# Value loads of two heads in one transfer, and the odd late blocks' score runs issued in turn for both row halves

## The chip, the cores and the metric

The kernel runs on one core of a Trainium2 chip. The metric is the device time of one execution in microseconds (us). Before the change three runs took 473.28 to 474.96 us, with the median at 474.31.

The core has five engines with a queue of their own: PE (TensorE, matmuls; PEld is its weight load), DVE (VectorE), ACT (ScalarE), POOL (GpSimd) and SP (SyncE). In this kernel SP alone issues the DMAs. Engines wait for each other by counting semaphores.

## The reference, cut to what matters

```python
# q, k, v: (2, 8, 768, 64) float32; n_sink 4, window 128
scores = q @ k^T / sqrt(64)
keep = (key < n_sink) | (0 <= row - key < window)
a = softmax(where(keep, scores, -1e9))
x = (a @ v), heads laid side by side          # (1536, 512)
x = relu(x @ w_in)**2 @ w_out                 # 512 -> 2048 -> 512
h = x @ w2_in                                 # 512 -> 1024
out = layer_norm(h * softmax(h)) * g_ln @ w2_out
```

All of it is float32. The change touches the attention alone (the first three lines behind the shapes, and the product with v).

## The kernel before, in words

The 16 heads are worked on as 8 pairs `p`; the two heads of a pair are called `u` and lie on the lower and the upper 64 partitions of `q_sb` and `k_sb`. A head has six blocks `i` of 128 query rows. Blocks 0 and 1 take 128 and 256 keys. The late blocks 2 to 5 take, for each half `h` of 64 rows, a band of 208 keys: the window (its own block and the part of the block before that it reaches) and 16 columns for the sinks. In `k_sb` the blocks lie in twos with the sinks' keys behind them, so that an even late block finds its 208 keys of a half in one run; an odd one finds them in three, of 128, 16 and 64 columns for the first half and of 64, 16 and 128 for the second (`key_runs`).

`score_group(p, k)` on PE issues the scores of a group of blocks: group 0 is blocks 0 and 1, group 1 blocks 2 and 3, group 2 blocks 4 and 5. A matmul has 64 rows of one head's q as its weights and one run of keys as its columns; by `u` it reads the lower or the upper half of the array's rows, by `h` it writes the lower or the upper half of the partitions, so (u, h) are the four quarters of the array. The trace has two passes for each of these float32 matmuls. L1444 to L1452 (loop over h, then over runs, then over u) set the order.

From there a block goes through DVE (`mask_group`, L1004: mask and row maximum), ACT (`exp_block`, L647), DVE (`invert`), POOL (L585: scale by the row's sum), PE (`turn_units`, L1468: transposes), ACT and DVE (`copy_turned`, L656 and L1023, one half each) and PE (`weigh`, L1515: times v). What is written out by hand in `banded_attention` of each engine is the order: PE does for pair p and m = 0, 1, 2 the transposes of group m, then the product with v of the group before, then the scores of the group four steps ahead. DVE splits the first weights of the next stage (L1110, `w_in_lo`) behind pair 5, when ACT has rounded them (L693).

`weigh` reads v from two tiles. `v_sb` holds the six blocks of both heads as they are. `v_mix` holds for each late block the keys of a half's band that lie in other blocks, put together with the sinks; its index e is 0 or 1 for the two halves. `load_v(p)` on SP fills both: one DMA of v_sb per head (L443), and per head two pieces of rows (L449 and L450) and two of sinks (L448 and L451) into v_mix. That is ten DMAs, each adding 16 to `v_in[b]`; PE waits in `weigh` for `V_LOADS` of them. SP's order is: the first q and k, q and k of pair 1, V of pairs 0 and 1, the gain; then a branch on the kind of mask; then for each later pair its q and k (L437 and L438, waiting for the scores of the pair before), its V (waiting for the sum of two pairs before) and, with some pairs, a piece of the next stage's weights (L474 and L475).

Behind the attention PE runs the two dense stages (L1573, L1591, L1641, L1615, L1667), each operand in a high and a low part.

Of the kernel before, what the change touches and what calls it, by code (L numbers as in the profile page):

```python
# [8 lines left out]
P = 128  # L9
NBH = BATCH * HEADS  # L10
PAIRS = NBH // 2
QB = SEQ // P
SINK_CAP = 16
# [7 lines left out]
HQ = P // 2  # L21
ROW_BAND = P + HQ + SINK_CAP
TAIL = ROW_BAND - P
# [32 lines left out]
def build(nc, q_t, k_t, v, limits_in_dram, w1_in, w1_out, w2_in, w2_out, g_ln, out):  # L56
# [50 lines left out]
    v_sb = att.take("v_sb", [P, 2, 2, QB, HEAD_DIM])  # L107
    keep_sinks = att.take("keep_sinks", [P, SINK_CAP])
    v_mix = att.take("v_mix", [P, 2, 2, 2, LATE, HEAD_DIM])
# [35 lines left out]
    at = mlp1.at  # L145
# [152 lines left out]
    def score_bank(g, u):  # L298

        return S_BANK + 2 * u + g % 2  # L300

    def sem(name):
        return nc.alloc_semaphore(name)
# [4 lines left out]
    v_in = [sem("v_in_even"), sem("v_in_odd")]  # L308
# [10 lines left out]
    mix_zero = sem("mix_zero")  # L319
# [80 lines left out]
    def wait(eng, semaphore, count):  # L400

        if isinstance(count, int) and count <= 0:
            return
        eng.wait_ge(semaphore, count)

    QK_LOADS = 2
    V_LOADS = 2 + 2 * 4
    WARM_UPS = 6

    def wait_projected(eng, n):  # L410
# [18 lines left out]
    with block as block:  # L429

        @block.sync
        def _(sp):
# [6 lines left out]

            def load_v(p):  # L440
                b = p % 2
                for u in range(2):
                    sp.dma_start(v_sb[:, b, u, :, :], v[2 * p + u, :, 0:QB, :]).then_inc(v_in[b], 16)  # L443
                if p < 2:
                    sp.wait_ge(mix_zero, 1)
                for u in range(2):
                    sinks = v[2 * p + u, 0:SINK_ROWS, QB, :].rearrange("(i s) d -> s i d", i=LATE)
                    sp.dma_start(v_mix[P - TAIL:HQ, b, u, 0, :, :], sinks).then_inc(v_in[b], 16)  # L448
                    sp.dma_start(v_mix[HQ:P, b, u, 0, :, :], v[2 * p + u, 0:HQ, 2:QB, :]).then_inc(v_in[b], 16)  # L449
                    sp.dma_start(v_mix[0:HQ, b, u, 1, :, :], v[2 * p + u, HQ:P, 1:QB - 1, :]).then_inc(v_in[b], 16)  # L450
                    sp.dma_start(v_mix[HQ:TAIL, b, u, 1, :, :], sinks).then_inc(v_in[b], 16)  # L451

            def load_first_qk():

# [7 lines left out]
            load_first_qk()  # L462
            load_qk(1)
            load_v(0)
            load_v(1)
            sp.dma_start(gain[:, :], g_ln).then_inc(gain_in, 16)

# [9 lines left out]
            def banded_loads():  # L477

                sp.wait_ge(scores_done, NP)
                load_qk(2)  # L480
                for p in range(2, PAIRS):
                    if p < LAST:
                        sp.wait_ge(scores_done, NP * p)
                        load_qk(p + 1)
                    sp.wait_ge(pv_done, 2 * (p - 1))
                    load_v(p)
                    if p in W1_AT:
                        load_w1(W1_AT[p])
                for part in range(len(W1_AT) + 1, W1_EARLY + 1):
                    load_w1(part)  # L490
# [57 lines left out]
        def _(pool):  # L548
# [8 lines left out]
                               base=0, pattern=[[-1, P]], channel_multiplier=1).then_inc(pool_const, 1)  # L557

            pool.wait_ge(pool_const, 4)
            pool.memset(v_mix[:, :, :, :, :, :].rearrange("p b u e i d -> p (b u e i d)"), 0.0).then_inc(mix_zero, 1)  # L560

            def band_mask(mask, kept):

# [394 lines left out]
        def _(dve):  # L958
# [266 lines left out]
            def e_sum(q, n):  # L1225

                prod, part, _, _ = SUM_OF[n]
                if n == 2:
                    dve.wait_ge(e_snap_done, SNAPS * (q + 1))
                    first = e_snap(3)  # L1230
                else:
                    dve.wait_ge(e_prod, NPROD * q + prod + 1)
                    dve.wait_ge(e_snap_done, SNAPS * q + part + 1)
                    first = ps[:, E_BANK[q % 2][prod], :]
                dve.tensor_tensor(e_snap(E_HOME[n]), first, e_snap(part), ALU.add).then_inc(e_sum_done, 1)  # L1235
# [192 lines left out]
        def _(pe):  # L1428
# [3 lines left out]
            def score_group(p, k):  # L1432

                b = p % 2
                for n in GROUPS[k]:
                    g = NP * p + n
                    if g == 0:
                        pe.wait_ge(qk_first, 16 * QK_LOADS)
                    if n == (1 if p == 0 else 0):
                        pe.wait_ge(qk_in[b], 16 * QK_LOADS * (p // 2 + 1))  # L1440
                    if g >= 2:
                        pe.wait_ge(masked, QB * ((g - 2) // NP) + PIECES[(g - 2) % NP][-1] + 1)
                    for i in PIECES[n]:
                        for h in range(2):  # L1444
                            for at, key, size in key_runs(i, h):
                                start = BAND_AT[i] - BAND_AT[PIECES[n][0]] + at
                                for u in range(2):
                                    rows = slice(HEAD_DIM * u, HEAD_DIM * (u + 1))
                                    keys = k_sb[rows, b, :, :].rearrange("d g k -> d (g k)")
                                    last = mm(ps[HQ * h:HQ * (h + 1), score_bank(g, u), start:start + size],  # L1450
                                              q_sb[rows, b, i * P + HQ * h:i * P + HQ * (h + 1)], keys[:, key:key + size],
                                              start=True, stop=True)  # L1452
                    last.then_inc(scores_done, 1)

            def key_runs(i, h):

                if i < 2:
                    return [(0, 0, BAND_WIDTH[i])]
                pair = BAND * ((i - 1) // 2)
                if i % 2 == 0:  # L1460
                    return [(0, pair + P + HQ * h, ROW_BAND)]
                prev = P - HQ * h
                return [(0, pair + HQ * h, prev), (prev, pair + 2 * P, SINK_CAP), (prev + SINK_CAP, pair + P, ROW_BAND - SINK_CAP - prev)]

            def turn(c, h, columns):

# [25 lines left out]
            def weigh(p, m):  # L1492

                b = p % 2
                if m == 0:
                    pe.wait_ge(v_in[b], 16 * V_LOADS * (p // 2 + 1))
                    wait(pe, x_lo_done, 2 * p - 1)
                if m == 2:
                    wait(pe, x_lo_done, 2 * p)
                pe.wait_ge(pt_low, NG * p + m + 1)  # L1500
                pe.wait_ge(pt_high, NG * p + m + 1)
                own = lambda j: lambda u: v_sb[:, b, u, j, :]
                mix = lambda e, i: lambda u: v_mix[:, b, u, e, i - 2, :]
                i = 2 * m
                if m == 0:
                    parts = [(own(0), 0, 0, 0, 2 * P), (own(1), 2, 0, P, P)]
                else:
                    parts = [(own(i - 1), 3, 1, 0, HQ), (own(i), 0, 0, HQ, P), (own(i + 1), 3, 0, 3 * HQ, HQ),
                             (mix(0, i), 1, 1, 0, HQ), (mix(1, i), 1, 0, HQ, HQ), (mix(0, i + 1), 2, 1, P, HQ), (mix(1, i + 1), 2, 0, 3 * HQ, HQ)]
                for n, (values, k, s, at, size) in enumerate(parts):  # L1510
                    col = P * i + at
                    for u in range(2):
                        chunk = (3 if m == 0 else 4) * u + k
                        moving = pt_sb[:, m, :, :, :].rearrange("p c s q -> p (c s q)")[:, P * chunk + HQ * s:P * chunk + HQ * s + size]
                        last = mm(ps[HEAD_DIM * u:HEAD_DIM * (u + 1), X_BANK + col // XW, col % XW:col % XW + size], values(u), moving,  # L1515
                                  start=(m != 1 and n == 0), stop=(m > 0 and n == len(parts) - 1), skip_group_check=True)
                if m > 0:
                    last.then_inc(pv_done, 1)
# [22 lines left out]
            def general_block(pp, b, u, i):  # L1541
# [10 lines left out]
                last.then_inc(gen_turned, 1)  # L1552
                pe.wait_ge(v_in[b], 16 * V_LOADS * (pp + 1))
                pe.wait_ge(gen_pt_done, n + 1)
# [233 lines left out]
```

## Time and profile before

| | |
|---|---|
| three runs, median (lowest to highest) | 474.31 us (473.28 to 474.96) |
| the profiled execution | 471.6 us |
| its span, first to last instruction | 469.8 us |
| PE busy | 456.6 us (97%) |
| DVE busy | 325.8 us (69%) |
| ACT busy | 293.2 us (62%) |
| POOL busy | 86.4 us (18%) |
| scores, L1450 | 640 passes, 31.1 us |
| V loads, v_sb | 16 of 192 KB |
| V loads, v_mix | 32 of 64 KB, 32 of 16 KB |

The busy share of an engine is a mean over stages. In the attention PE, ACT and DVE are all near full, and small waits pass from one to the other; later PE is nearly alone. A pass of a matmul is shown with its latency, so neighbouring passes overlap in the trace, and a stretch is read from one group's start to the next one's.

### The profile page before, as it was taken

To read this page: it belongs to the slowest core of one execution; us is meant where nothing else is said; L and a number is where in the kernel's file an instruction comes from. 1 tells how busy PE (TensorE), PEld (TensorE's weight loads), DVE (VectorE), ACT (ScalarE), POOL (GpSimd) and SP (SyncE) were. 2 spreads that over 40 slices of the span, in tenths; PEclk is the share of its full clock that TensorE was granted. 3 is DMA by queue.
4 is the path that set the end of the run, shared out by engine and by line. 5 is a ranking of instruction groups with operands and counts; after the bars stand their busy time and mean duration, and the time that the engine had idled before them with its cause. 6 is when DMAs were issued, how large, how long until landed. Compare 5 with 4: busy or idle time off the path is not lost.

```text
span 469.8 us, 8577 instructions
## 1 busy us (share of the span) xinstructions
PE 456.6 (97%) x3250; PEld 373.8 (80%) x3250; DVE 325.8 (69%) x790; ACT 293.2 (62%) x624; POOL 86.4 (18%) x95
## 2 busy tenths in 40 slices
PE   6899989999999999999999999999999999999997
PEld 4688767888888878888888888888887888888885
DVE  6798875546687667665866558997669595857471
ACT  3899986556675556766667578764374746545441
POOL 4756554013441000000000200134203030000000
PEclk9999999999999999999999999999999999999999
DMA  6557566563001101011010162330000101000011
GB/s 218 182 160 256 174 231 201 191 227 122 1 0 45 45 0 46 23 46 45 23 46 22 46 221 70 114 90 23 0 0 1 45 1 45 24 23 24 23 46 45
DMA packets 20218, 36.94 MB, mean 79 GB/s; under 512 B 4944, under 2 KB 9296, under 8 KB 20048
## 3 DMA queue, kind: packets, MB, share of 16 engines
q1 hardware_dynamic: 20176, 36.39, 23.7%
q8 instruction: 25, 0.41, 0.4%
q14 instruction: 17, 0.14, 0.1%
HBM read 33.23 MB, written 3.15 MB: 77 GB/s over the span
## 4 chain that ended last, share of the span: by engine, by line
PE 88%; SPq 3%; DVE 3%; ACT 3%; issue 1%; DMA 1%
PE ps L1591 28%; PE ps L1641 16%; PE ps L1667 13%; PE ps L1615 10%; PE ps L1573 9%; PE ps L1450 4%; PE ps L1515 4%; PE ps L1468 3%; PE ps L1650 2%; DMA k_sb<-in_k_t 1%; ACT probs L647 1%; SPq L450 1%; DVE expo L1362 1%; SPq L451 1%; DVE y_lo_even L1154 0%
## 5 line engine op out<-in xcount | busy, mean ns | idle before, releaser
L1591 PE MATMUL ps<-act_hi,w_out_hi 128*128 128x512 f32 x192 | 74.7, 389 | 0.0
L1591 PE MATMUL ps<-act_hi,w_out_lo 128*128 128x512 f32 x192 | 74.7, 389 | 0.0
L1591 PE MATMUL ps<-act_lo,w_out_hi 128*128 128x512 f32 x192 | 74.7, 389 | 0.0
L647 ACT ACTIVATE probs<-probs,neg_max 128x208 f32<-128x208 f32 (+2 forms) x96 | 43.2, 454 | 7.4 <-DVE neg_max L1004 7.4
L585 POOL TENSOR_TENSOR probs<-probs,row_inv 128x416 f32<-128x416 f32 (+2 forms) x48 | 40.5, 865 | 29.1 <-DVE row_inv L1017 29.1
L793 ACT ACTIVATE e_snaps_home<-e_snaps_home 128x512 f32<-128x512 f32 x32 | 20.1, 628 | 35.4 <-DVE e_snaps_home L1235 35.4
L1591 PEld LDWEIGHTS ps<-act_hi,w_out_hi 128*128 128x128 f32 x192 | 36.0, 188 | 7.5
L1591 PEld LDWEIGHTS ps<-act_lo,w_out_hi 128*128 128x128 f32 x192 | 36.0, 188 | 7.5
L1591 PEld LDWEIGHTS ps<-act_hi,w_out_lo 128*128 128x128 f32 x192 | 36.0, 188 | 7.5
L1667 PE MATMUL ps<-w_out_hi,ln_hi 128*128 128x512 f32 x96 | 38.3, 399 | 0.1
L1667 PE MATMUL ps<-w_out_hi,ln_lo_sb 128*128 128x512 f32 x96 | 37.5, 391 | 0.0
L1667 PE MATMUL ps<-w_out_lo,ln_hi 128*128 128x512 f32 x96 | 37.4, 389 | 0.0
L1450 PE MATMUL ps<-k_sb,q_sb 64*64 64x128 f32 (+4 forms) x640 | 31.1, 302 | 5.5 <-DMA k_sb<-in_k_t 2.5
L1450 PEld LDWEIGHTS ps<-k_sb,q_sb 64*64 64x64 f32 x640 | 21.2, 145 | 11.7 <-DVE neg_max L1004 4.2
L898 ACT ACTIVATE expo<-neg_h,ff_negmax 128x1024 f32<-128x1024 f32 x12 | 13.8, 1153 | 24.0 <-DVE ff_negmax L1347 24.0
L1340 DVE CUSTOM_DVE_ANT_0 neg_h<-ps,snaps 128x512 f32<-128x512 f32 x18 | 12.2, 684 | 21.1 <-PE ps L1615 21.1
L1119 DVE CAST act_hi<-act_sq 128x512 fp32r<-128x512 f32 x16 | 6.8, 428 | 28.2 <-ACT act_sq L707 25.3
L613 POOL TENSOR_TENSOR w_out_lo<-w_out_raw,w_out_hi 128x512 fp32r<-128x512 f32 x8 | 17.3, 2158 | 47.4 <-ACT w_out_hi L750 47.4
L1573 PE MATMUL ps<-x_hi,w_in_hi 128*128 128x512 f32 x64 | 25.2, 394 | 0.0
L1573 PE MATMUL ps<-x_lo,w_in_hi 128*128 128x512 f32 x64 | 24.9, 390 | 0.0
L1573 PE MATMUL ps<-x_hi,w_in_lo 128*128 128x512 f32 x64 | 24.9, 389 | 0.0
L702 ACT ACTIVATE ps<-ps 128x512 f32<-128x512 f32 x16 | 9.3, 582 | 23.4 <-PE ps L1573 23.4
(190 smaller groups left out, 1153.5 us busy)
## 6 DMA issues: line engine op xcount, KB each, us to landing
w_out_ring<-in_w_out SPq DMA_DIRECT2D x32, 256.0 KB, 2.7
w_in_raw<-in_w_in SPq DMA_DIRECT2D x12, 512.0 KB, 3.7
w_out_raw<-in_w_out SPq DMA_DIRECT2D x8, 512.0 KB, 4.6
v_sb<-in_v SPq DMA_DIRECT2D x16, 192.0 KB, 2.9
out<-out_sb SPq DMA_DIRECT2D x12, 256.0 KB, 2.0
k_sb<-in_k_t SPq DMA_DIRECT2D x7, 408.0 KB, 5.8
q_sb<-in_q_t SPq DMA_DIRECT2D x7, 384.0 KB, 3.9
v_mix<-in_v SPq DMA_DIRECT2D x32, 64.0 KB, 2.6
```

Source lines behind the costliest of these rows:

```text
L585: pool.tensor_tensor(rows, rows, inv, ALU.mult).then_inc(probs_ready, 1)
L613: pool.tensor_tensor(w2_out_lo[:, f, :], w2_out_raw[:, f, :], w2_out_hi[:, f, :], ALU.subtract).then_inc(w2_ready, 1)
L647: last = nc.scalar.activation(probs[:, b, u, cols], probs[:, b, u, cols], ACT.Exp, scale=-1.0, bias=neg_max[:, b, u, i:i + 1], accum_out=r ...
L793: nc.scalar.activation(part, part, ACT.Relu).then_inc(e_relu_done, 1)
L1450: last = mm(ps[HQ * h:HQ * (h + 1), score_bank(g, u), start:start + size], q_sb[rows, b, i * P + HQ * h:i * P + HQ * (h + 1)], keys[:, key ...
L1468: return nc.tensor.transpose(ps[:, PT_BANK + h, HQ * c:HQ * (c + 1)], columns[half, :], identity[half, half])
L1515: last = mm(ps[HEAD_DIM * u:HEAD_DIM * (u + 1), X_BANK + col // XW, col % XW:col % XW + size], values(u), moving, start=(m != 1 and n == 0 ...
L1573: last = mm(ps[:, H_BANK + u, :], w[:, u, c, :], x[:, c, t * TILE1:(t + 1) * TILE1], start=(c == 0 and m == 0), stop=(c == DC - 1 and m == 2))
L1591: last = mm(ps[:, Y_BANK[t] + c, :], w[slot][:, c * P:(c + 1) * P], a[slot], start=(first and m == 0), stop=(final and m == 2), skip_group ...
L1615: last = mm(ps[:, PROD_BANK[n], :], y[:, c, :], w[:, c, :], start=(FRESH[n] and c == 0 and m == 0), stop=(c == 1 and m == 2), skip_group_c ...
L1641: last = mm(ps[:, E_BANK[q % 2][n], :], w[:, c, :], x[:, c, :], start=(FRESH[n] and c == 0 and m == 0), stop=(c == 1 and m == 2), skip_gro ...
L1667: last = mm(ps[:, O_BANK + u, :], a, w[:, f, :], start=(f == 0 and m == 0), stop=(f == FC2 - 1 and m == 2))
```

## The change

In `load_v` the two heads of a pair go in one DMA each: v_sb as one of 128 partitions x 2 x 384 elements, the two row pieces of v_mix as 64 x 2 x 256 each. For that the tile v_mix is turned so that the half e stands before the head u. The sinks keep a DMA for each head and half and now come last. `V_LOADS` goes from 10 to 7.

In `score_group` the loop takes the runs of both halves in turn: first run of h = 0 (both heads), first run of h = 1, second run, and so on. `key_runs` hands out the second half's runs of an odd late block from the back, so that 128 meets 128, 16 meets 16 and 64 meets 64.

```diff
-    V_LOADS = 2 + 2 * 4
+    V_LOADS = 1 + 2 + 2 * 2
...
             def load_v(p):
                 b = p % 2
-                for u in range(2):
-                    sp.dma_start(v_sb[:, b, u, :, :], v[2 * p + u, :, 0:QB, :]).then_inc(v_in[b], 16)
+                both = v[2 * p:2 * p + 2, :, :, :].rearrange("a p c d -> p a c d")
+                sp.dma_start(v_sb[:, b, :, :, :], both[:, :, 0:QB, :]).then_inc(v_in[b], 16)
                 if p < 2:
                     sp.wait_ge(mix_zero, 1)
+                sp.dma_start(v_mix[HQ:P, b, 0, :, :, :], both[0:HQ, :, 2:QB, :]).then_inc(v_in[b], 16)
+                sp.dma_start(v_mix[0:HQ, b, 1, :, :, :], both[HQ:P, :, 1:QB - 1, :]).then_inc(v_in[b], 16)
                 for u in range(2):
                     sinks = v[2 * p + u, 0:SINK_ROWS, QB, :].rearrange("(i s) d -> s i d", i=LATE)
-                    sp.dma_start(v_mix[P - TAIL:HQ, b, u, 0, :, :], sinks).then_inc(v_in[b], 16)
-                    sp.dma_start(v_mix[HQ:P, b, u, 0, :, :], v[2 * p + u, 0:HQ, 2:QB, :]).then_inc(v_in[b], 16)
-                    sp.dma_start(v_mix[0:HQ, b, u, 1, :, :], v[2 * p + u, HQ:P, 1:QB - 1, :]).then_inc(v_in[b], 16)
-                    sp.dma_start(v_mix[HQ:TAIL, b, u, 1, :, :], sinks).then_inc(v_in[b], 16)
+                    sp.dma_start(v_mix[P - TAIL:HQ, b, 0, u, :, :], sinks).then_inc(v_in[b], 16)
+                    sp.dma_start(v_mix[HQ:TAIL, b, 1, u, :, :], sinks).then_inc(v_in[b], 16)
...
-                        for h in range(2):
-                            for at, key, size in key_runs(i, h):
+                        for runs in zip(key_runs(i, 0), key_runs(i, 1)):
+                            for h, (at, key, size) in enumerate(runs):
...
-                return [(0, pair + HQ * h, prev), (prev, pair + 2 * P, SINK_CAP), (prev + SINK_CAP, pair + P, ROW_BAND - SINK_CAP - prev)]
+                runs = [(0, pair + HQ * h, prev), (prev, pair + 2 * P, SINK_CAP), (prev + SINK_CAP, pair + P, ROW_BAND - SINK_CAP - prev)]
+                return runs if h == 0 else runs[::-1]
...
-                mix = lambda e, i: lambda u: v_mix[:, b, u, e, i - 2, :]
+                mix = lambda e, i: lambda u: v_mix[:, b, e, u, i - 2, :]
```

PE's queue, from the transposes of pair 0's first group (L1468) over the scores of pair 1's blocks 2 and 3; 64x208, 64x128 and so on are the rows of q and the columns of a run, ps is PSUM:

```order
-L1468 MATMUL ps<-identity,probs 128x64 x12
+L1469 MATMUL ps<-identity,probs 128x64 x12
 L1450 MATMUL ps<-k_sb,q_sb 64x208 x4
-L1450 MATMUL ps<-k_sb,q_sb 64x128 x2
-L1450 MATMUL ps<-k_sb,q_sb 64x16 x2
+L1450 MATMUL ps<-k_sb,q_sb 64x128 x4
+L1450 MATMUL ps<-k_sb,q_sb 64x16 x4
 L1450 MATMUL ps<-k_sb,q_sb 64x64 x4
-L1450 MATMUL ps<-k_sb,q_sb 64x16 x2
-L1450 MATMUL ps<-k_sb,q_sb 64x128 x2
```

The second half's 128 and 16 have moved up to the first half's; the two 64s were neighbours already, and the even block's four matmuls (64x208) stand as before.

SP's queue before, from the V load of pair 0 (in_v is v in memory; the rows from L448 to L451 stand once for each head):

```order
L443 DMA v_sb<-in_v 128x384 x2
L448 DMA v_mix<-in_v 16x4x64
L449 DMA v_mix<-in_v 64x256
L450 DMA v_mix<-in_v 64x256
L451 DMA v_mix<-in_v 16x4x64
```

And after, the same load:

```order
L443 DMA v_sb<-in_v 128x2x384
L446 DMA v_mix<-in_v 64x2x256
L447 DMA v_mix<-in_v 64x2x256
L450 DMA v_mix<-in_v 16x4x64
L451 DMA v_mix<-in_v 16x4x64
```

Here only the two sink rows (L450 and L451) stand twice. What follows in SP's queue, the V load of pair 1, the branch and the q and k of pair 2, stands three issues further up for each V load ahead of it.

## Rows read from the trace of the kernel before

**Rows 1.** The page, part 1: busy time and share of the span.

```profile
PE 456.6 (97%) x3250; PEld 373.8 (80%) x3250; DVE 325.8 (69%) x790; ACT 293.2 (62%) x624; POOL 86.4 (18%) x95
```

**Rows 2.** Busy time by window: stretch, us; PE, PEld, DVE, ACT, POOL; granted clock; DMA.

```profile
84.00:160.00 76.00, 76.00 (x336) 62.87 (x336) 50.22 (x77) 47.25 (x82) 17.27 (x8) 1.00 0.27 94
```

**Rows 3.** The chain of waits, 0 to 45 us: start, us, what.

```profile
4.04 0.43 SPq L443
...
15.43 0.60 SPq L451
...
17.86 4.07 DMA k_sb<-in_k_t
...
21.97 0.88 PE ps L1450 x16
```

**Rows 4.** Timeline of PE: start, us, instruction, count, idle time before it and its end.

```profile
21.97 0.88 PE L1450 MATMUL ps<-k_sb,q_sb 64*64 64x128 f32 x16 [0.92 <-DMA k_sb<-in_k_t]
...
64.50 0.88 PE L1450 MATMUL ps<-k_sb,q_sb 64*64 64x128 f32 x16 [1.61 <-DMA k_sb<-in_k_t]
```

**Rows 5.** The chain of waits again, 60 to 70 us.

```profile
61.86 0.60 ACT pt_sb L656
...
67.75 0.95 PE ps L1450 x19
```

**Rows 6.** Busy time by window; then ACT's waits, 21 to 62.2 us: us, times, longest.

```profile
21.97:62.00 40.03, 39.59 (x918) 31.91 (x920) 34.06 (x173) 36.78 (x141) 23.79 (x29) 1.00 0.65 216
...
ACT pt_sb L656 <- PE ps L1468: 2.9, 8, 0.5
ACT x_hi L661 <- PE ps L1515: 0.2, 1, 0.2
```

**Rows 7.** PE: windows; timeline; groups (mean ns) in 32.38:32.5, 33.42:33.6, 32.38:33.61.

```profile
32.38:32.79 0.41, 0.41 (x13) 1.00 0.86 257
32.79:33.62 0.83, 0.83 (x30) 1.00 0.98 385
38.01:38.82 0.81, 0.81 (x20) 1.00 0.37 94
...
32.38 0.41 PE L1450 MATMUL ps<-k_sb,q_sb 64*64 64x208 f32 x4
...
L1450 PE MATMUL ps<-k_sb,q_sb 64*64 64x208 f32 x4 | 0.4, 387 | 0.0
...
L1450 PE MATMUL ps<-k_sb,q_sb 64*64 64x128 f32 x4 | 0.4, 284 | 0.0
L1450 PE MATMUL ps<-k_sb,q_sb 64*64 64x16 f32 x1 | 0.2, 206 | 0.0
...
L1450 PE MATMUL ps<-k_sb,q_sb 64*64 64x128 f32 x8 | 0.8, 276 | 0.0
...
L1450 PE MATMUL ps<-k_sb,q_sb 64*64 64x16 f32 x8 | 0.4, 192 | 0.0
```

**Rows 8.** The chain of waits, 70 to 84 us.

```profile
70.64 1.23 PE ps L1450 x27
```

**Rows 9.** PE's groups, 8.9:13.3; DVE's waits, 6:21; POOL's timeline.

```profile
L1450 PE MATMUL ps<-k_sb,q_sb 64*64 64x128 f32 x24 | 3.1, 435 | 0.7 <-DVE neg_max L1004 0.6
...
DVE probs L1004 <- PE ps L1450: 3.0, 3, 1.1
...
11.76 1.61 POOL L585 TENSOR_TENSOR probs<-probs,row_inv 128x256 f32<-128x256 f32 x2 [3.68 <-DVE row_inv L1017]
```

**Rows 10.** Timeline of SP, the prologue: start, us, issue.

```profile
3.09 0.43 SPq L437 DMA_DIRECT2D q_sb<-in_q_t  x1
...
9.77 0.91 SPq L443 DMA_DIRECT2D v_sb<-in_v  x2
...
11.20 0.47 SPq L449 DMA_DIRECT2D v_mix<-in_v  x1
11.71 0.60 SPq L450 DMA_DIRECT2D v_mix<-in_v  x1
```

More of the change, by code:

```diff
@@ L559, in _ @@
             pool.wait_ge(pool_const, 4)
-            pool.memset(v_mix[:, :, :, :, :, :].rearrange("p b u e i d -> p (b u e i d)"), 0.0).then_inc(mix_zero, 1)
+            pool.memset(v_mix[:, :, :, :, :, :].rearrange("p b e u i d -> p (b e u i d)"), 0.0).then_inc(mix_zero, 1)
             def band_mask(mask, kept):
```

## The prediction

> **What bounds the kernel now.** I read the page first: TensorE (PE) is busy 97% of the span [rows 1], so time can be won where PE waits, or where it works without being full. The change touches the attention alone, the first 84 us. Behind it PE is busy without a gap, 76.00 of 76.00 us up to 160 us [rows 2]: whatever the attention ends earlier, the work behind it starts earlier, and I count that through to the end.
>
> Inside the attention I read the chain of waits. Up to 17.86 us it is SP's queue, one DMA issue after another: the two V loads take it from 4.04 to 16.03 us, then come the branch and the q and k of pair 2, and that k lands 4.07 us after its issue at 17.86 [rows 3]. PE stood 0.92 us for it before 21.97 [rows 4]. From there the chain is PE's work up to 61.86 us, then ScalarE (ACT) and VectorE (DVE) up to 67.75, where PE comes in again [rows 5]. In the 40.03 us from 21.97 to 62.00 PE is busy 39.59, ACT 36.78, DVE 34.06, GpSimd 23.79 [rows 6]. ACT is next in line, 3.25 us behind.
>
> **The score runs.** An odd late block (3 and 5 of each pair) has two row halves, each with runs of 128, 16 and 64 columns. Before, one half goes through its three runs and then the other; after, the two 128s stand next to each other, then the 16s, then the 64s. The matmuls are the same in number and size. What do neighbouring halves cost? An even late block has its four matmuls of 208 columns (two heads, two halves) side by side, and takes 0.41 us from its first start to the next block's. Its first four passes take 387 ns each and all four end within 0.41 us, so they start within 0.02 us of each other [rows 7]: the four quarters of the array work at once. The odd block has the same 208 columns per half and takes 0.83 us, up to the transposes behind it [rows 7]. From 33.42 to 33.60 what is left is the last half's 128 run, four passes and one of 16, and by the order of the program the first half's 128 stands alone in the same way at the block's start; the short runs of both halves lie next to each other in between. By the even block's rate a 128 run costs 0.41 x 128 / 208 = 0.25 us, whether one half or both are in it. Two of them make 0.50, and 0.33 of the 0.83 is left for the short runs and the turn to the transposes, which costs some 0.05 (blocks 0 and 1, 384 columns, take 0.81 up to the transposes, [rows 7], where the even block's rate gives 0.76). The change takes away one of the two lonely 128 runs: I take **0.25 us** per odd block. The lower bound is 0; the upper is 0.83 - 0.41 = 0.42, an odd block as dense as the even one, which the short runs will not allow (192 ns for a pass of 16 columns against 276 for one of 128, [rows 7]). The even block is the nearer row for the big runs, hence a choice above the middle.
>
> On the path lie the ten odd blocks between 21.97 and 61.86 (pairs 2 to 6): 10 x 0.25 = 2.5 us of PE. One more lies behind: block 5 of pair 7, in the PE piece at 70.64 [rows 8], 0.25 us. Block 3 of pair 7 comes at 67.75 and gains nothing, since what follows it on PE, the transposes of pair 6, waits for DVE's copy in any order. The four blocks of pairs 0 and 1 lie before 21 us. There a 128-column pass takes 435 ns where it takes 276 later, so TensorE runs nearer 1.2 than 2.4 GHz up to 13.3 us, whatever the column of the granted clock says, and DVE stands 3.0 us for PE in three waits [rows 9]. At that level a block saves up to 0.25 x 435 / 276 = 0.39, so the four save at most 2 x 0.39 + 2 x 0.25 = 1.3 us, and at least 0, if GpSimd's scaling (first group at 11.76 us, 1.61 us, [rows 9]) and not PE decides when the first transposes start. I take 0.7, the middle, since DVE's waits for PE feed that scaling too.
>
> **The V loads.** Ten issues per pair become seven; bytes are the same, and the count that PE waits for follows. Removed per pair: one load of v_sb (0.91 us for two, so 0.45), one of the kind of L449 (0.47) and one of the kind of L450 (0.60) [rows 10], with the gaps of 0.04 behind them: 1.6 us. The pieces that remain are larger, but the issue of a 384 KB q takes SP 0.43 us, no more than one of the 192 KB loads of v_sb [rows 10], so size doesn't set it; bounds 0 and 1.6 per pair, I take 1.6. For the first two pairs that is 3.2 us of SP, so k of pair 2 lands at about 18.7 instead of 21.93. PE asks for it at 21.05 now, and at 20.35 with the 0.7 above: the **0.92 us** go whole (bounds 0 and 0.92). In later pairs SP saves 1.6 us and PE no more than 0.5, so the loads come no later against PE than now. The one other wait for k, 1.61 us before 64.50 (pair 7, [rows 4]), is not on the chain, which runs from ACT at 61.86 over the split of the first weights to PE at 67.75 [rows 5]: nothing is counted for it. Sinks last within a V load, the turned layout of v_mix and GpSimd's zero fill over the same bytes change no form that an engine reads or writes; they cost nothing, and SP's issues hide the order.
>
> The Trainium skill speaks against this part: "DMA: Bandwidth & Descriptors", section "Issuing engines are not separate DMA queues", calls the sequencer's time to start a DMA usually small relative to the DMA itself. By that the 0.92 would be 0 and the sum 0.92 smaller. The rows disagree here: issues alone hold the chain for the first 17.86 us [rows 3].
>
> **The cover.** From 21 us on ACT must follow. Its waits for PE in that stretch are 2.9 us in eight pieces for the transposes and 0.2 for a sum [rows 6]: beyond what the start gives it, ACT can move up by 3.1 us and no more. PE would win 0.92 + 2.5 = 3.4. I count 3.1; what ACT lacks then is late next.
>
> **Sum.** 0.7 (start) + 3.1 (k wait and score blocks up to 61.86) + 0.25 (pair 7) = 4.05 us. The profiled execution took 471.6 us, 469.8 of it span, so it would take 467.55. The runs shown have their median at 474.31, 2.7 above the profiled one; I keep that difference: 474.31 - 4.05 = **470.3 us**.
>
> **Rivals.**
> 1. *ACT takes the bound early.* Its idle pieces lie in fixed places, 0.5 us at the longest [rows 6]; where PE's gain comes behind them, ACT keeps its lag. With half of the 3.1 and half of the start: 0.35 + 1.55 + 0.25 = 2.15 us, 472.2. For it: 36.78 of 40.03 us busy. Against: the eight waits are spread over the stretch as the score blocks are. Chance 0.25.
> 2. *Only the loads work.* The runs change places but the odd block stays near 0.83 us, because its time lies in the number of passes and not in which quarters they use. Then 0.92 remains, 473.4. For it: a pass of 16 columns takes 192 ns, one of eight times the columns 276 [rows 7]. Against: the four passes within 0.02 us. Chance 0.10. The Trainium skill has a rule of that kind ("TensorE: Matmul & The Clock Gate", section "Wait — 56ns, not 53.3ns?": start to start of matmuls never below about 25 ns). By it the block's 24 passes need an estimated 0.60 us, it would save 0.13 at most, and the sum would be about 2.7. The four passes within 0.02 us don't show that floor [rows 7].
> 3. *It doesn't do what it says on SP*: a merged issue takes as long as the pair did. Then 0.7 + 2.5 + 0.25 = 3.45 us, 470.9; that lies within the forecast's own range and gets no chance of its own.
> 4. *Slower.* The short runs of the two halves don't overlap when equal ones come together, for instance because the weights of both halves are swapped in the same moment at every pass. Now 16 and 64 of one half lie beside 64 and 16 of the other in some 0.28 us (0.33 less the turn); in turn they would take 0.56, and if the 128s then take what they take now, every odd block loses 0.28: the ten, one in pair 7 and one at the start make 3.4, less 0.92, so 476.8. It decides from the point where a short pass can't start beside its neighbour half's. Against: the even block's quarters do, though with 208 columns [rows 7]. Chance 0.07.
> 5. *More than forecast.* 0.42 saved per odd block and 1.3 at the start: ACT still caps the middle at 3.1, so 1.3 + 3.1 + 0.42 = 4.8, 469.5. Chance 0.08.
>
> **How the numbers follow.** Forecast (3.2 to 4.6 us won, 469.7 to 471.1) 0.50, rival 1 0.25, rival 2 0.10, rival 4 0.07, rival 5 0.08. The likeliest is 470.3. The range takes rival 5 with some room for the runs' own spread, and rival 2: 469.0 to 473.4; outside are the slower case and a few of the ends. A measurement tells about 0.3% (1.4 us) from no change. Faster by more: the forecast, rival 5 and most of rival 1, 0.80. Within: rival 2 and the weak end of rival 1, 0.13. Slower: 0.07.
>
> **What would show it.** In the profile after: an odd block of about 0.58 us, and a PE piece of late scores of about 0.98 instead of 1.23; no wait for k before pair 2's scores; k of pair 2 issued at about 14.7 instead of 17.86; ACT's waits for transposes between 22 and 58 us nearly gone; the PE piece of pair 7's last scores at about 66.8 instead of 70.64. It would be wrong if the odd block stays above 0.75, if ACT's waits stay while PE begins to wait for ACT's copies, or if SP's merged issues take over 0.9 us each.

## The result and the profile after

The changed kernel takes 467.87 us (median of 6 runs, 466.89 to 470.3), the kernel before, with the runs beside it counted in, 473.79 us (6 runs, 471.32 to 474.96). The ratio is 0.9889, with a 95% interval of 0.9858 to 0.992. The kernel is faster by 5.9 us; the forecast was 4.05 us, and the time lies 1.1 us below the range. Of 61 further runs of the kernel before, made beside the experiments, one (573.71 us at a granted clock of 0.756) counts only in the median of 473.13 below and nowhere else.

The profiled execution of the changed kernel took 469.49 us, 467.7 of it span. Against the profiled execution of before (471.6) that is 2.1 us only. The two pages' executions thus lie on different sides of their medians, and that is part of what follows.

The page first, PE's share and the group of the score passes:

```profile
PE 453.2 (97%) x3250; PEld 371.1 (79%) x3250; DVE 325.1 (70%) x790; ACT 293.0 (63%) x624; POOL 86.5 (18%) x95
...
L1450 PE MATMUL ps<-k_sb,q_sb 64*64 64x128 f32 (+4 forms) x640 | 26.8, 302 | 4.5 <-DMA k_sb<-in_k_t 1.9
```

The same 640 passes keep PE busy 26.8 us instead of 31.1. A wait for k is still named as what ended most of the idle time there.

Busy time by window. The first row is one whole pair, from the late scores of one pair to those of the next; the second and third are the even and the odd late block of one piece. The columns are those of [rows 2]: stretch, us; PE, PEld, DVE, ACT, POOL; clock; DMA.

```profile
22.26:29.96 7.70, 7.54 (x192) 6.24 (x188) 6.84 (x36) 7.67 (x30) 5.07 (x6) 1.00 0.58 181
24.89:25.30 0.41, 0.41 (x11) 0.36 (x13) 0.38 (x3) 0.41 (x3) 0.07 (x1) 1.00 0.63 151
25.30:25.86 0.56, 0.56 (x30) 0.49 (x22) 0.56 (x2) 0.56 (x3) 0.56 (x2) 1.00 0.72 197
```

The odd block takes 0.56 us where it took 0.83 [rows 7]. The row for one whole pair of the kernel before, with the same 192 matmuls, 30 ACT instructions and 36 DVE instructions, is this:

```profile
32.38:40.40 8.02, 8.02 (x192) 6.52 (x188) 6.93 (x36) 7.67 (x30) 5.06 (x6) 1.00 0.65 199
```

These two rows are the main reading of this case. Before, a pair lasts 8.02 us, and PE is busy for all of them. After, PE is busy for 7.54, but a pair lasts 7.70, and ACT is busy 7.67 of those. PE's busy time fell by 0.48 us per pair, and the pair became shorter by 0.32: then ACT was full.

PE's timeline after (start, us, instruction, count, and in brackets the idle time before it and what ended it):

```profile
19.87 0.88 PE L1450 MATMUL ps<-k_sb,q_sb 64*64 64x128 f32 x16
...
22.26 1.03 PE L1450 MATMUL ps<-k_sb,q_sb 64*64 64x208 f32 x32
...
44.44 0.88 PE L1450 MATMUL ps<-k_sb,q_sb 64*64 64x128 f32 x16 [1.40 <-DMA k_sb<-in_k_t]
...
47.38 0.38 PE L1516 MATMUL ps<-pt_sb,v_sb 128*64 128x128 f32 x4 [1.06 <-issue]
...
61.53 0.88 PE L1450 MATMUL ps<-k_sb,q_sb 64*64 64x128 f32 x16 [0.47 <-DMA k_sb<-in_k_t]
...
64.24 0.38 PE L1516 MATMUL ps<-pt_sb,v_sb 128*64 128x128 f32 x4 [0.83 <-issue]
...
75.76 0.50 PE L1574 MATMUL ps<-x_hi,w_in_hi 128*128 128x512 f32 x1
```

Pair 2's first scores start at 19.87 without a wait, 2.10 us earlier than in [rows 4]. Pair 5's would start at 43.04, 2.98 earlier than before (46.02), but now wait 1.40 us for their k. The last row is the first matmul of the dense stage; in the profile of before it starts at 77.84. From it to the end of the span all thirteen traces of this case have 391.9 us, to a tenth. So everything that differs between two of these executions lies ahead of that matmul, and its start can stand for the time.

SP's queue in the prologue:

```profile
4.03 0.43 SPq L443 DMA_DIRECT2D v_sb<-in_v  x1
4.51 0.96 SPq L446 DMA_DIRECT2D v_mix<-in_v  x1
5.51 0.67 SPq L447 DMA_DIRECT2D v_mix<-in_v  x1
...
12.13 0.43 SPq L466 DMA_DIRECT2D gain<-in_g_ln  x1
...
13.95 1.19 SPq L438 DMA_DIRECT2D k_sb<-in_k_t  x1
```

The two V loads end at 12.10 instead of 16.03 [rows 3], and k of pair 2 is issued 3.91 us earlier.

The chain of waits, pieces between 33 and 66 us:

```profile
34.61 0.43 SPq L474
...
35.08 1.27 SPq L475
...
36.87 7.53 DMA k_sb<-in_k_t
...
44.44 0.88 PE ps L1450 x16
...
46.32 1.06 issue
...
49.93 0.60 ACT pt_sb L656
50.53 1.80 ACT probs L647 x8
...
65.92 0.68 PE ps L1450 x23
```

Where before the chain was PE's work up to 61.86 [rows 5], it now runs through SP and the k of pair 5, and from 49.93 on through ACT.

### The profile page after: what moved, and what is told of

Its sections match the earlier page's. It is cut to its first block, busy times and chain, and to the rows that moved or that the text cites. A ratio compares the mean times of both kernels' runs of the same rounds, so it can differ in the third digit from the quotient of the medians.

```text
span 467.7 us, 8553 instructions
## 1 busy us (share of the span) xinstructions
PE 453.2 (97%) x3250; PEld 371.1 (79%) x3250; DVE 325.1 (70%) x790; ACT 293.0 (63%) x624; POOL 86.5 (18%) x95
## 4 chain that ended last, share of the span: by engine, by line
PE 85%; ACT 5%; DVE 4%; issue 2%; DMA 2%; SPq 1%; POOL 0%; POOLq 0%
PE ps L1592 28%; PE ps L1642 16%; PE ps L1668 13%; PE ps L1616 10%; PE ps L1574 9%; PE ps L1450 3%; ACT probs L647 3%; PE ps L1516 2%; PE ps L1651 2%; PE ps L1469 2%; DMA k_sb<-in_k_t 2%; ACT pt_sb L656 1%; DVE expo L1362 1%; DVE probs L1004 1%; DVE y_lo_even L1154 0%
## 5 line engine op out<-in xcount | busy, mean ns | idle before, releaser
L1450 PE MATMUL ps<-k_sb,q_sb 64*64 64x128 f32 (+4 forms) x640 | 26.8, 302 | 4.5 <-DMA k_sb<-in_k_t 1.9
L1450 PEld LDWEIGHTS ps<-k_sb,q_sb 64*64 64x64 f32 x640 | 18.1, 145 | 10.7 <-DVE neg_max L1004 3.8
```

## The experiments

The times, with the start of the first dense matmul in each one's profiled execution. Three batches were run, each beside its own runs of the kernel before (medians 472.92, 473.13 and 472.49).

| kernel | us, median (lowest to highest) | ratio to before, 95% interval | dense stage starts |
|---|---|---|---|
| before, unchanged, run as an experiment | 473.63 (471.63 to 478.61) | 1.0018 [0.9989, 1.0048] | 78.05 |
| changed, run again | 468.75 (468.04 to 471.43) | 0.9919 [0.9888, 0.9951] | 74.81 |
| loads merged alone | 470.86 (469.67 to 472.58) | 0.9962 [0.9944, 0.9979] | 76.31 |
| scores in turn alone | 475.68 (473.1 to 477.74) | 1.005 [1.0019, 1.0081] | 83.86 |
| scores in turn, V of pair 1 later | 470.85 (467.82 to 472.43) | 0.9949 [0.9928, 0.9969] | 74.09 |
| changed, lengths not matched | 469.74 (467.95 to 472.2) | 0.9919 [0.9889, 0.995] | 78.45 |
| changed, weight pieces later | 469.14 (467.02 to 470.42) | 0.9922 [0.9893, 0.9951] | 73.29 |
| scores alone, pair 3's q and k held | 476.72, one run | | 83.00 |
| before, V of pair 1 later | 471.78 (469.63 to 475.83) | 0.9981 [0.9947, 1.0015] | 75.86 |
| changed, V of pair 1 and weights later | 468.11 (466.96 to 469.42) | 0.9891 [0.9842, 0.9941] | 74.97 |
| scores alone, again | 474.8, one run | | 81.04 |

**Both kernels once more.** No edit: how far do the two repeat?

> The changed kernel once more, to see another of its executions in a profile. Theory A and B: ratio 0.986 to 0.992. If the profiled execution was an unlucky one (469.49 against a median of 467.87), its wait of 1.40 us for k of pair 5 and PE's stalls of 1.06 and 0.83 us within a product with v are smaller here; if they belong to the kernel they stand in the same places with the same size, within 0.3 us.

> The kernel before once more, to see another of its executions in a profile. Ratio 1.000 within 0.3%. Theory B: an execution of 474 us shows waits of PE for k or stalls of PE in the attention that are 2 us or more above the 2.5 us for k of the execution of 471.6 us. Theory A: the difference between executions lies elsewhere (behind 84 us or ahead of the first scores).

The changed kernel gives 0.9919, the kernel before 1.0018. The medians of this batch are 4.2 us apart (472.92 and 468.75), the first measurement had 5.9: the intervals overlap, and the size lies between. The changed kernel's timeline of PE shows pair 5's wait again, within the 0.3 us that the expectation allows:

```profile
44.19 0.88 PE L1450 MATMUL ps<-k_sb,q_sb 64*64 64x128 f32 x16 [1.15 <-DMA k_sb<-in_k_t]
```

The other stalls of the page don't come back in this size: the one behind pair 5's k is 0.37 instead of 1.06 us, the one of 0.83 is gone, and pair 7 waits for no k, though PE stands 1.75 us for DVE a little later. In the second execution of before, the chain of waits has a piece that the first had not:

```profile
58.36 7.22 DMA k_sb<-in_k_t
...
65.63 0.88 PE ps L1450 x16
```

Here it is pair 7's k that sets the end; PE stood 2.54 us for it. In the execution of the page that wait was 1.61 [rows 4] and lay beside the chain. The two executions differ by 0.21 us at the dense stage, and 0.23 of that stands already at pair 2's scores (22.20 against 21.97); so the longer wait cost next to nothing. With 471.8 us this is a short execution like the first, and what the expectation asks of one of 474 us stays unanswered.

**The loads alone.** The score loops as before, the V loads as in the change.

```diff
+                both = v[2 * p:2 * p + 2, :, :, :].rearrange("a p c d -> p a c d")
+                sp.dma_start(v_sb[:, b, :, :, :], both[:, :, 0:QB, :]).then_inc(v_in[b], 16)
...
     for h in range(2):
         for at, key, size in key_runs(i, h):
```

> The V loads merged, the scores' order as before. Theory A (the sum by terms, with the start and the score blocks as the larger part): the wait of 0.92 us for k of pair 2 goes and little else, so 0.9 to 1.2 us faster than before, ratio about 0.998; odd late block still 0.83 us. Theory B (the runs before lose most to late loads, more in the usual execution than in the profiled one): 3 us or more faster, ratio 0.994 or less, and no wait for k of over 0.3 us left in the profile.

2.1 us faster, between what the two theories say. Timeline of PE:

```profile
20.97 0.88 PE L1450 MATMUL ps<-k_sb,q_sb 64*64 64x128 f32 x16
...
62.47 0.88 PE L1450 MATMUL ps<-k_sb,q_sb 64*64 64x128 f32 x16 [1.12 <-DMA k_sb<-in_k_t]
```

Pair 2 waits no longer, which was forecast at 0.92 and is worth 1.00 here (20.97 after 21.97). The other 1.1 us of the medians are not in that place. Pair 7's wait is 0.49 us shorter than on the page of before, and the dense stage starts 1.53 earlier.

**The scores alone.** The V loads as before, the loops as in the change.

```diff
     for runs in zip(key_runs(i, 0), key_runs(i, 1)):
         for h, (at, key, size) in enumerate(runs):
...
-                sp.dma_start(v_sb[:, b, :, :, :], both[:, :, 0:QB, :]).then_inc(v_in[b], 16)
+                for u in range(2):
+                    sp.dma_start(v_sb[:, b, u, :, :], v[2 * p + u, :, 0:QB, :]).then_inc(v_in[b], 16)
```

> The score runs in turn, the V loads as before. Theory A: odd late block about 0.57 us as in the changed kernel, gain 2.5 to 3.5 us, ratio 0.993 to 0.995. Theory B: PE reaches its waits for k and v earlier and stands there longer, so at most 2 us faster, ratio 0.996 or more, with waits for k of over 2 us in sum in the profile.

This half of the change alone makes the kernel slower, 1.005 with an interval clear of 1. The odd blocks are as fast as in the changed kernel (pieces of 1.03 us). What it costs is seen on PE:

```profile
24.98 1.56 PE L1450 MATMUL ps<-k_sb,q_sb 64*64 64x128 f32 x16 [5.04 <-DMA k_sb<-in_k_t]
...
52.42 0.88 PE L1450 MATMUL ps<-k_sb,q_sb 64*64 64x128 f32 x16 [2.25 <-DMA k_sb<-in_k_t]
```

PE asks for pair 2's k at 19.94 us, 1.1 earlier than before, but SP still issues it only at 18.55, behind the V loads, and it takes 6.38 us to land instead of 4.07 [rows 3]. Then the wait costs a second time. Busy time and granted clock by window:

```profile
22.00:23.00 1.00, 0.00 (x0) 0.00 (x0) 0.00 (x0) 0.00 (x0) 0.00 (x0) 1.00 0.95 335
23.00:24.00 1.00, 0.00 (x0) 0.00 (x0) 0.00 (x0) 0.00 (x0) 0.00 (x0) 0.63 0.90 363
24.00:25.00 1.00, 0.02 (x4) 0.02 (x4) 0.00 (x0) 0.00 (x0) 0.00 (x0) 0.50 0.16 64
25.00:26.00 1.00, 1.00 (x16) 0.71 (x16) 0.00 (x0) 0.00 (x0) 0.00 (x0) 0.50 0.06 26
```

While PE stands, the granted clock falls to 0.50, the lower of its two levels (1.2 instead of 2.4 GHz), and the first scores behind the wait take 1.56 us where they take 0.88.

**The scores alone, again, and with the next pair held back.** The first has no edit. In the second the q and k of pair 3, which in the experiment above went out right behind those of pair 2 and shared the DMA engines with them, wait for pair 2's first scores.

```diff
-                        sp.wait_ge(scores_done, NP * p)
+                        sp.wait_ge(scores_done, NP * p + (1 if p == 2 else 0))
```

> The kernel with the scores in turn alone, looked at a second time. Theory S (the long wait for k of pair 2 belongs to this order of issues): PE waits 3.5 us or more for k at the first scores of pair 2, at 23 to 25.5 us, and that piece takes over 1.2 us instead of 0.88. Theory F (a single disturbed transfer made it): the wait there is 0.5 to 2 us and the piece takes 0.88 us.

> Scores in turn, V loads as before, and the q and k of pair 3 held until the first scores of pair 2 are done. Theory S (k of pair 2 is late there because the q and k of pair 3 share the DMA engines with it): k lands 4.1 to 4.6 us after its issue and PE waits 2 to 3 us. Theory F (a fetch of instructions on one DMA engine holds up that engine's share of k): 6 us or more after its issue, PE waits 4 us or more, and TensorE's granted clock falls behind the wait.

In the repetition the wait before pair 2 is 3.24 us and that k lands 5.15 us after its issue. 3.24 is short of the 3.5 named, but the piece behind it takes 1.56 us, two more waits of 1.99 and 2.25 follow, and the time is above before's again: the effect is no single accident. With pair 3 held back, the chain of waits has:

```profile
17.94 5.42 DMA k_sb<-in_k_t
...
23.41 1.56 PE ps L1450 x16
```

5.42 us lie between the two numbers; PE's wait is 3.47 us. The next pair's transfers are not the main reason why this k takes over 5 us where before's took 4.07.

The kept traces tell more of that reason. The landing of a q and its k is counted by 32 increments of one semaphore, 16 for each load. In these three runs all but the last one or two of the 32 are there at 22.28, 22.02 and 21.86 us (the first run, its repetition, pair 3 held), 3.7 to 4.1 us after k's issue; the last comes at 24.93, 23.12 and 23.36, and PE waits for it. With pair 3 held the DMA engines are all but still by then, with a busy share of 0.02 from 22 to 23 us. One 16 KB packet of the queue that the profile calls "instruction" runs from 21.34 to 22.34, and the last packet of k starts at 22.32, as it ends. In the other two runs such a packet also falls inside the load (19.75 to 22.04 and 20.09 to 21.38). In before there is one too, from 20.96; there the last increment is 0.5 us behind the one ahead of it. This fits theory F, that one share of k stands behind a fetch of instructions, though not the 6 us it names. No run takes the fetch away, so it is read from times and not shown by an experiment.

**The place in SP's queue.** The scores in turn and ten V issues, but the V of pair 1 behind the q and k of pair 2; then the same move in the kernel before.

```diff
             load_v(0)
-            load_v(1)
...
                 load_qk(2)
+                load_v(1)
```

> Scores in turn, V loads in ten issues as before, but those of pair 1 stand behind the q and k of pair 2 in SP's queue. Theory Q (the scores in turn alone are slower because SP's queue brings k of pair 2 too late, and the merged loads help by their place ahead of it): k of pair 2 issued by 14 us and no wait of PE for it, time within 0.4% of the changed kernel, ratio 0.988 to 0.994. Theory N (the number of V issues in every later pair counts too): a wait for k or v of over 1 us stands elsewhere and the ratio is 0.996 or more.

> The kernel before with its old order of scores and its ten V issues per pair; only the V issues of pair 1 are moved behind the q and k loads of pair 2. Theory P (the loads' gain is the place in SP's queue ahead of k of pair 2): k of pair 2 is asked for before 14 us instead of 17.86, PE's first scores of pair 2 show no wait for k, and the time falls by as much as with the merged loads, 1.6 to 2.6 us below the kernel before. Theory N (the smaller number of issues matters in every pair, since V of each pair stands ahead of q and k of the next): the wait at pair 2 goes as well, but later waits for k stay as before, and the time falls by 1.0 us or less.

With the scores in turn this move alone turns 1.005 into 0.9949. k of pair 2 is issued at 12.51 and PE doesn't wait for it. So the loss of the scores alone came from the place of that k. The ratio lies between what the two theories say: it stays behind the changed kernel, though its profiled execution is a short one (467.82 us); in the timeline it has a wait that the changed kernel has at 0.47 us only:

```profile
62.05 0.88 PE L1451 MATMUL ps<-k_sb,q_sb 64*64 64x128 f32 x16 [2.74 <-DMA k_sb<-in_k_t]
```

In the kernel before the move takes away the wait at pair 2 and gives 0.9981, an interval of 0.9947 to 1.0015; pair 7 waits 2.08 us. By its median (0.7 us faster) that is what theory N says: seven issues instead of ten are worth something in the later pairs too. But the interval reaches into theory P's range and overlaps with that of the merged loads, so the split of the loads' 2.1 us into place and number isn't settled.

**The lengths not matched.** The changed kernel, with the second half's runs of an odd block from the front: 128 beside 64, 16 beside 16.

```diff
-                return runs if h == 0 else runs[::-1]
+                return runs
```

> The changed kernel with the second half's runs in their old order, so that 128 stands beside 64, 16 beside 16 and 64 beside 128. Theory M (the lengths matter, since a run waits for its own quarter only): odd block longer by some 0.1 us, the piece of late scores 1.06 to 1.10 us instead of 0.96, 0.3 to 1.0 us slower than the changed kernel. Rival (only the neighbourhood of the halves counts): 0.96 as in the changed kernel, same time.

PE's timeline:

```profile
24.95 1.07 PE L1450 MATMUL ps<-k_sb,q_sb 64*64 64x208 f32 x32
...
46.92 0.38 PE L1515 MATMUL ps<-pt_sb,v_sb 128*64 128x128 f32 x4 [1.89 <-issue]
```

The piece takes 1.07 us against 1.03 with the lengths matched and 1.30 before. Nearly all of the gain comes from the turn between the halves; matching the lengths gives 0.04 us per piece, and its 0.9919 can't be told from the changed kernel's. The profiled execution is a long one (472.2) because of the second row: the product with v stood 1.89 us for something that the profile doesn't name. The granted clock then fell to 0.50 from 49 to 51 us, and pair 5 took 11.24 us where an undisturbed pair of this kernel takes 7.74: 3.50 more, of which the stall itself is 1.89.

**The waits for k taken out.** First, the weight pieces go out one pair later and behind the q and k instead of ahead of them; then, in the last kernel, the V of pair 1 is moved as above as well.

```diff
-W1_AT = {3: 1, 5: 2}
+W1_AT = {4: 1, 6: 2}
...
-                    sp.wait_ge(pv_done, 2 * (p - 1))
-                    load_v(p)
                     if p in W1_AT:
                         load_w1(W1_AT[p])
+                    sp.wait_ge(pv_done, 2 * (p - 1))
+                    load_v(p)
```

> The changed kernel with the two early pieces of the next stage's weights behind the q and k of pairs 5 and 7 instead of ahead of them. Theory Q: the wait of 1.40 us for k of pair 5 and that for pair 7 go, 1 to 2 us faster than the changed kernel, ratio 0.983 to 0.990. Rival (ACT holds the rate there): PE's waits for k become waits for ACT, same time within 0.3%.

> The changed kernel, with the V issues of pair 1 behind q and k of pair 2, and with the W1 pieces one pair later and ahead of the wait for the old V buffer. Theory A (ACT and the stalls of PE bound the stage once k is there): PE shows no wait for k, the ACT copies and the unexplained stalls take it up, and the time is that of the changed kernel within 0.7 us. Theory K (each wait for k still costs its length): the two waits of the changed kernel, 1.40 and 0.47 us, come back, and the time is 1.3 to 1.9 us below the changed kernel, a ratio to the kernel before of 0.985 to 0.988.

In the first, pair 5's k is issued at 34.65 and lands in 4.5 us instead of 7.53, and PE waits for no k at all. This shows that the weight pieces ahead of it made the new wait: they held up both its issue and its transfer. Its profiled execution starts the dense stage earliest of all, at 73.29, and still the median isn't below the changed kernel's: 0.9922 against 0.9889 and 0.9919, the time that the rival names. But not by the rival's wait: instead of a wait for ACT, its trace has a stall of 1.40 us in a product with v. The last kernel has no wait for k from pair 2 on either, and 468.11 us, 0.9891. PE's waits there, from 15 to 85 us:

```profile
PE ps L1517 <- issue: 1.5, 2, 0.8
PE ps L1470 <- issue: 1.3, 5, 0.7
PE ps L1470 <- ACT pt_sb L657: 1.2, 1, 1.2
PE ps L1451 <- DVE neg_max L1005: 0.8, 1, 0.8
```

The waits for k are gone, and theory A holds: the time is that of the changed kernel. One reason is seen at the end of the attention of this last kernel. PE is idle in pieces between 60 and 66 us, and then its timeline has this row:

```profile
66.77 1.82 PE L1451 MATMUL ps<-k_sb,q_sb 64*64 64x208 f32 x32
```

The piece takes 1.82 us instead of 1.03, at a granted clock of 0.57 from 66 to 68 us. Time that PE wins earlier is in part spent there on waiting for ACT and DVE, and on the clock.

## Why the prediction was right in its parts, and where it was wrong

The measured time lies below the forecast's range, and the step that put the range too high is the last one of the sum, from the profiled execution to the median. The terms ahead of it name the right things; the start and the cover were off in size, and one wait was missed.

**The odd block: right.** Forecast 0.25 us less per block, and a piece of 0.98 us. Measured: 0.83 to 0.56, 0.27 less, and from 24.89 to 25.86 us 0.97 for the piece. Two such blocks make 0.54 per pair; where PE goes through a pair without a wait, from 48.22 to 55.69 us, the pair takes 7.47 instead of 8.02. Block 3 of pair 7 gained nothing for the end, as forecast: 1.39 us from its scores at 65.92 to the next transposes, against 1.38 before. Rival 2 (nothing gained) falls with it. So does the rule of a floor between matmul starts that the prediction cites beside this rival: the 24 passes took 0.56 us, less than the 0.60 estimated there. (The 0.13 that the prediction lets this floor save doesn't follow from its numbers: 0.83 less 0.60 and the turn's 0.05 is 0.18.) Rival 4's mechanism (short runs that don't overlap) falls too; but its sign was near: the scores alone do make the kernel slower, by the late k and not by the pieces.

**The V loads: right.** 3.2 us less of SP forecast, 3.93 measured; k of pair 2 issued at 13.95 instead of the 14.7 forecast; the 0.92 gone. The surplus is about one long issue, of 1.43 us, that stood among the V loads before and now is that k's own, 1.19 us. So k lands 3.26 us earlier, at 18.66 where 18.7 was forecast. Rival 3 falls: the two V loads take SP 4.25 and 3.78 us instead of 5.69 and 6.26. The sign "over 0.9 us each" was drawn too sharply: the merged issues of the first load take 0.43, 0.96 and 0.67 us and single later ones up to 1.39, but single issues before took up to 1.47. The Trainium skill, "DMA: Bandwidth & Descriptors", section "Issuing engines are not separate DMA queues", calls the time to start a DMA usually small relative to the DMA itself. For a single issue the trace agrees, 0.43 us against the 4.07 us until that k landed; for a queue of them it doesn't: with six issues fewer and the same bytes, k of pair 2 was issued 3.91 us earlier.

**The start: the term was too small.** Forecast 0.7, in bounds of 0 to 1.3. Pair 2 is asked for at 19.87 where it was at 21.05, so 1.18. DVE's waits for PE, on which the 0.7 leaned, did not shrink (3.0 before, 3.2 after), and POOL's first scaling came 0.45 earlier (11.31 against 11.76); the rest came behind that. It is the scores' doing: alone they ask for pair 2 at 19.94, the loads alone at 20.97.

**The cover: the step that failed inside the attention.** The prediction summed up ACT's waits for PE, 3.1 us [rows 6], and let ACT move up by all of them. But those waits don't lie where PE gained: 1.2 us of them lie before 32.38 us and 1.0 in the pair behind the stall of 0.44, from 49.18 to 57.20; the other pairs have 0.3 each. In an undisturbed pair ACT is busy 7.67 of 8.02 us, so it can gain 0.35 there, and got 0.32. Over the five pairs on the path that is 1.6 us, not the 2.2 that were left of the 3.1 behind the k wait. The row of one pair stood in the trace of before and would have told it. This was rival 1's mechanism, with a milder price than the rival had. By chance the two errors cancel: 2.10 for the start with the k wait, 1.6 for the pairs and 0.27 for pair 7 make 3.97 against the 4.05 forecast. That 3.97 is reckoned, as if no other wait had come.

**The next wait: not foreseen.** "In later pairs SP saves 1.6 us and PE no more than 0.5, so the loads come no later against PE than now." PE had won 2.98 us by pair 5. SP did issue its k 3.20 us earlier (36.87 against 40.07), but the transfer, behind two weight pieces, took 7.53 us instead of 5.8. Before, PE's asking at 46.02 came 0.15 us after the landing; now it comes 1.40 before it. That wait and the longer stall behind it (1.06 for 0.44) take about 2.0 of the 3.97 back in the profiled execution, which leaves 1.95; measured from page to page, 2.08. Two of the prediction's signs suffer by it: pair 7's last scores come at 68.75 instead of about 66.8, and ACT's waits for PE are gone up to 44 us but come back behind pair 5's k.

**From one execution to the median: the step that failed.** "I keep that difference" took 2.7 us between page and median, from three runs of before, and kept them for the changed kernel. Neither holds. The 72 further runs of before (60 beside the experiments, 12 as one) have their median at 472.92, 1.3 above the page's execution (in the first measurement it was 2.2). For the changed kernel the page's execution lies 1.6 above the median, and its second trace's 0.2 below. From 472.92 the same 4.05 us would have given 468.9; all 12 runs of the changed kernel have 468.42. So the gain was forecast in about the right size, by the luck just told, and the starting point was 1.4 us too high: by all runs the gain is 4.5 us, and the 5.9 of the first measurement come from the few that it compares.

What an execution loses beyond a short one goes with the clock. The 24 of those 72 runs with a mean granted clock of 1.000 have a median of 471.84 us, the other 48 of 473.60. Of the changed kernel's 12 runs, the seven at 1.000 have 468.09 and the other five 469.50. Between runs of the same kind the change is thus worth 3.7 to 4.1 us. Which waits bring the clock down in the longer executions of before isn't shown, as both its traces are of short ones; in the scores alone it is a long wait for k.

**The parts are no sum.** In one batch the loads alone give -2.1 us, the scores alone +2.8, both together -4.2. Had each been costed as if alone, the sum would be +0.7. The faster scores need the earlier k; the prediction costed the k wait with the loads present and so never saw what the scores alone would do.

**Open:** the stalls of 0.1 to 1.9 us in the product with v, mostly at its four passes of 128 columns, that the profile puts down to nothing. The kept traces narrow it: there are 14 of them over 0.1 us in all traces, and each ends 1.3 to 1.6 us after the end of a 16 KB packet of the instruction queue, however long it is (the one of 1.89 us ends at 46.92, the packet at 45.36; before's stall of 0.44 us ends at 48.34, the packet at 46.86). That PE waits there for its own instructions is likely by this, but no run tests it. Also open are whether the k of the scores alone would land in time without the fetch, and the split of the loads' gain between place and number.

## What to carry to other kernels

Take the room of the next engine from its busy time in one undisturbed period of the loop, not from the sum of its waits over the stage. When PE gets faster, list every transfer that it asks for and by how much each was early; one that was in time by 0.15 us is the next wait, and a wait of some us costs again in the clock. A range around a single profiled execution needs the spread of that kernel's executions, in both directions, and three runs don't give it.

## What the runs showed of the hardware

A wait of 5.04 us on PE brought the granted clock from 1.00 to 0.50 before PE went on, and the pieces behind it took 1.56 instead of 0.88 us; a wait of 2.25 us was followed by a piece at 0.88 and, 3 us later, by one of 1.83 instead of 1.03. Behind the stall of 1.89 us above, pieces of 1.52 instead of 1.07 us followed. The price of a stall is thus partly paid behind it.

The clock column can be silent where passes are slow. From 8 to 13 us the changed kernel's windows give a granted clock of 1.00, those of the last kernel 0.52. PE's groups by form from 8.9 to 13.3 us (busy us, mean ns of one, idle time before) have the same 24 score passes of 128 columns at the same time in both, first the changed kernel's, then the last one's, and they take as long under either record:

```profile
L1450 PE MATMUL ps<-k_sb,q_sb 64*64 64x128 f32 x24 | 2.1, 444 | 0.6 <-DVE neg_max L1004 0.5
```

```profile
L1451 PE MATMUL ps<-k_sb,q_sb 64*64 64x128 f32 x24 | 2.1, 443 | 1.0 <-DVE neg_max L1005 0.9
```

A transfer of k of 408 KB took between 3.6 and 7.8 us from issue to landing. Two things that go with a long one are seen: other transfers ahead of it (4.5 and 7.53 us for pair 5's, with the weight pieces behind it and ahead of it), and a last share that comes late. Of the 32 increments for pair 7's q and k in the second execution of before, 31 are there at 64.09 us and the last at 65.59; a 16 KB instruction packet runs from 62.45 to 63.44.
